# Expert stage: two more weight tiles loaded ahead into read token columns, two reorderings, and seven extra narrow matmuls

**Profiler page.** The page is one execution under the profiler, slowest core; times in us unless marked ns, Lnnn a source line. Parts: engine busy times, 40 slices in busy tenths (PEclk is TensorE's granted clock), DMA queues, the critical chain, the costliest instruction groups (busy, mean ns, idle before and its releaser), DMA issues. The chain is left out here.

```text
span 812.8 us, 13708 instructions
## 1 busy us (share of the span) xinstructions
PE 773.9 (95%) x5264; PEld 628.1 (77%) x5264; DVE 465.0 (57%) x957; ACT 315.4 (39%) x654; POOL 176.8 (22%) x112
## 2 busy tenths in 40 slices
PE   6889999999999999999999999999999999998976
PEld 3337878787877777889999999899999999985334
DVE  7997767767676776776533534444454353345133
ACT  7976565656664765433211211211121121123122
POOL 6675445534553350010100100100010000000000
PEclk9999999999999999999999999999999999999985
DMA  6899544236225301520100100010000007783998
GB/s 190 257 322 328 217 165 150 78 136 225 77 106 183 121 25 53 186 49 1 39 1 1 31 11 0 1 40 1 1 0 1 1 1 258 257 297 122 335 349 273
DMA packets 52480, 99.26 MB, mean 122 GB/s; under 512 B 6208, under 2 KB 22336, under 8 KB 50368
## 3 DMA queue, kind: packets, MB, share of 16 engines
q1 hardware_dynamic: 52416, 98.39, 36.5%
HBM read 82.97 MB, written 15.41 MB: 121 GB/s over the span
## 5 line engine op out<-in xcount | busy, mean ns | idle before, releaser
L1023 ACT ACTIVATE g_hi<-g 128x384 fp32r<-128x384 f32 x96 | 50.4, 525 | 303.3 <-DVE g L988 303.3
L984 DVE TENSOR_SCALAR neg<-h,alpha 128x384 f32<-128x384 f32 x96 | 59.3, 617 | 181.6 <-PE h L949 181.4
L855 ACT ACTIVATE prob<-prob,nmax 128x576 f32<-128x576 f32 x128 | 98.7, 771 | 92.7 <-DVE nmax L805 92.6
L949 PE MATMUL h<-x_hi,w_in_hi 128*128 128x384 f32 x384 | 129.7, 338 | 0.0
L805 DVE CUSTOM_DVE_ANT_0 prob<-scores,bias 128x576 f32<-128x576 f32 x128 | 91.6, 752 | 66.7 <-PE scores L731 53.0
L949 PE MATMUL h<-x_hi,w_in_lo 128*128 128x384 f32 x384 | 129.1, 336 | 0.0
L949 PE MATMUL h<-x_lo,w_in_hi 128*128 128x384 f32 x384 | 129.0, 336 | 0.0
L964 PE MATMUL y<-w_out_hi,g_hi 128*128 128x512 f32 x288 | 112.6, 391 | 0.0
L964 PE MATMUL y<-w_out_lo,g_hi 128*128 128x512 f32 x288 | 112.1, 389 | 0.0
L964 PE MATMUL y<-w_out_hi,g_lo 128*128 128x512 f32 x288 | 112.1, 389 | 0.0
L731 PE MATMUL scores<-k_hi,q_st 128*128 128x288 f32 x336 | 96.5, 311 | 2.3 <-DVE nmax L805 2.3
(11 more groups left out here) (157 smaller groups left out, 1246.5 us busy)
## 6 DMA issues: line engine op xcount, KB each, us to landing
expert_weights<-moe_w_dram SPq DMA_DIRECT2D x22, 1024.0 KB, 7.7
qk_raw<-qk_dram SPq DMA_DIRECT2D x16, 1184.0 KB, 5.9
expert_weights<-moe_w_dram SPq DMA_DIRECT2D x16, 512.0 KB, 9.0
bias_rows<-out_sb SPq DMA_DIRECT2D x24, 288.0 KB, 4.1
v<-v_dram SPq DMA_DIRECT2D x16, 320.0 KB, 3.0
bias<-bias_rows SPq DMA_DIRECT2D x16, 288.0 KB, 3.2
x_raw<-inverses SPq DMA_DIRECT2D x12, 384.0 KB, 5.0
out_dram<-xx SPq DMA_DIRECT2D x18, 256.0 KB, 3.2
```

The source lines that it names most:

```text
L855: act.activation(self.prob_of(s), self.prob_of(s), ACT.Exp, bias=self.nmax[:, k:k + 1], scale=-1.0, accum_out=keep.total[:, u % 2, col:col ...
L949: last = pe.matmul(self.h[n % 3][:, 0:MLP_CHUNK], weights.in_tile(part, f, kt), x[:, kt, :], start=kt == 0 and x is keep.x_hi and part is ...
L984: dve.tensor_scalar(self.neg[n % 2][:], bank, 0.0, keep.alpha[:, f:f + 1], ALU.min, ALU.mult).then_inc(self.neg_made, 1)
L1023: act.activation(self.g_hi[n % 3][:], self.g[n % 2][:], ACT.Copy).then_inc(self.g_hi_made, 1)
```

**Starting point.**

| what | before |
|---|---|
| median of 3 runs, us | 814.58 (814.2 to 816.38) |
| the profiled execution's own time, us | 814.53 |
| its span in the profile, us | 812.8 |
| PE busy | 773.9 us, 95% |
| DVE busy | 465.0 us, 57% |
| ACT busy | 315.4 us, 39% |
| read from and written to HBM | 82.97 and 15.41 MB |

**Computes.**

```python
def _moe2_ref(x, phi, w1, w2):            # x: 2304 x 512, phi: 512 x 32
    logits = x @ phi
    d = softmax(logits, axis=0)           # over the tokens
    slot_input = (d.T @ x).reshape(8, 4, 512)
    for e in range(8):                    # w1[e]: 512 x 1024, w2[e]: 1024 x 512
        h = np.maximum(slot_input[e] @ w1[e], 0.0)
        slot_out[e] = h @ w2[e]
    c = softmax(logits, axis=1)           # over the slots
    return c @ slot_out.reshape(32, 512)
```

**Modification.** Two more weight tiles of the second group (four instead of two) have places outside those of the first group: columns 0 to 1023 of the tokens, which are free once the first piece of the gather has read them (`tokens_read`). The small buffers that lay there move to token columns 1024 to 2047, and the places of the output move with them. In attention, the turning of the tail tile of the unit before stands between the two scores of step 1 instead of behind both, and VectorE's copies of it likewise. In the expert stage `take_hidden(3)` stands before `c_low(2)` and `c_low(3)`. Seven matmuls, 128x128 by 128x256 in float32, whose results nothing reads, are put in five places of TensorE's program ahead of waits.

```diff
@@ -80,7 +80,7 @@
 PACKS = -(-TOKENS // P // STRIPS)
 PIECES = ((0, 1), (2, 3), (4,))
 SPARE = 672
-EARLY_TILES = 2
+EARLY_TILES = 4
 
 
 def when(eng, sem, value):
@@ -775,6 +775,10 @@
             pe.wait_ge(keep.consts_in, 32)
         if u < UNITS:
             score(2 * p)
+        if p == 1 and u > 0:
+            turn(u - 1, TAIL_TILE)
+            turn_fifth(u - 1, TAIL_TILE)
+        if u < UNITS:
             if u == 0 and p < LATE_STEPS:
                 bias.late_wait(pe, p + 1)
             score(2 * p + 1)
@@ -782,9 +786,6 @@
             turn(u - 1, 6)
             turn(u - 1, 7)
             turn_fifth(u - 1, 7)
-        if p == 1 and u > 0:
-            turn(u - 1, TAIL_TILE)
-            turn_fifth(u - 1, TAIL_TILE)
         if p > 0 and u < UNITS:
             turn(u, 2 * p - 2)
             turn(u, 2 * p - 1)
@@ -831,14 +832,15 @@
 
         if u < UNITS:
             negate(2 * p)
+        if p == 1 and u > 0:
+            take(u - 1, TAIL_TILE)
+            take_fifth(u - 1, TAIL_TILE)
+        if u < UNITS:
             negate(2 * p + 1)
         if p == 0 and u > 0:
             take(u - 1, 6)
             take(u - 1, 7)
             take_fifth(u - 1, 7)
-        if p == 1 and u > 0:
-            take(u - 1, TAIL_TILE)
-            take_fifth(u - 1, TAIL_TILE)
         if p > 0 and u < UNITS:
             take(u, 2 * p - 2)
             take(u, 2 * p - 1)
@@ -1071,7 +1073,9 @@
         x2, phi, consts = mk.scratch, mk.phi, mk.consts
         with ExitStack() as early:
             second_early = early.enter_context(nc.sbuf_tensor("second_early", [P, ABREAST, 512], F32))
-        weights = {**weights, "early": (mk.early_tile, second_early)}
+        read_places = [mk.xx[:, :, 512 * k:512 * k + 512] for k in range(2)]
+        weights = {**weights, "early": (mk.early_tile, second_early, *read_places)}
+        unread = [mk.xx[:, k, 8 * P + 512 * i:8 * P + 512 * i + 512] for k in range(3) for i in range(2)]
         spread_hi, spread_lo = (sb(name, [P, D_MODEL], F32R) for name in ("spread_hi", "spread_lo"))
         pick = sb("pick", [P, groups, 2, 3 * SLOTS], F32R)
         sb("under_early", [P, ABREAST * 512 - 2 * D_MODEL - groups * 2 * 3 * SLOTS])
@@ -1084,14 +1088,14 @@
         late_xt = mk.late_xt[:]
 
         c_split = [x[0:3 * SLOTS, kt] for x in (mk.x_hi, mk.x_lo) for kt in range(d_tiles)][:chunks]
-        slot_t = x2[:, 4, 0:d_tiles * SLOTS].rearrange("p (t s) -> p t s", s=SLOTS)
+        slot_t = unread[4][:, 0:d_tiles * SLOTS].rearrange("p (t s) -> p t s", s=SLOTS)
 
         in_one = chunks - 1
         c_width = in_chunk * 3 * SLOTS
         c_flat = [x[:].rearrange("p t n -> p (t n)") for x in mk.x_raw]
         c_rep = [c_flat[c // in_one][:, c_width * (c % in_one):c_width * (c % in_one + 1)] for c in range(chunks)]
-        hidden, hidden_t = [x2[:, k, :] for k in (0, 1)], [x2[:, k, :] for k in (2, 3)]
-        partial = x2[:, 4, :]
+        hidden, hidden_t = unread[0:2], unread[2:4]
+        partial = unread[4]
         d_tok, c_exp = (c_flat[1][:, c_width + k * tiles * SLOTS:c_width + (k + 1) * tiles * SLOTS].rearrange(
             "p (t s) -> p t s", s=SLOTS) for k in range(2))
         sb("spare", [P, SPARE // 4])
@@ -1126,6 +1130,7 @@
         column_moved, strips_made = sem("column_moved"), sem("strips_made")
         c_less_max, c_made = sem("c_less_max"), sem("c_made")
         c_turned, c_hi_made, c_lo_made = sem("c_turned"), sem("c_hi_made"), sem("c_lo_made")
+        tokens_read = sem("tokens_read")
         gathered_in, partial_moved = sem("gathered_in"), sem("partial_moved")
         slot_turned, slot_moved = sem("slot_turned"), sem("slot_moved")
         h_relu = sem("h_relu")
@@ -1156,7 +1161,7 @@
             return [STRIPS * c + q for c in PIECES[k] for q in range(pack_tiles(c))]
 
         def out_place(col, t):
-            return (10 + tiles * col + t) % (2 * tiles)
+            return (tiles + tiles * col + t) % (2 * tiles)
 
         def used_after(n, i=3):
 
@@ -1171,6 +1176,8 @@
                         freed = expert_place(1, n - 4, i)
                         if freed is not None:
                             sp.wait_ge(weights_used, used_after(*freed))
+                        elif i >= 2:
+                            sp.wait_ge(tokens_read, 1)
                         load_expert_tile(sp, mk, weights, w1, w2, n // 4, n % 4, i)
                 for col in range(2):
                     for t in range(0, tiles, 2):
@@ -1223,6 +1230,8 @@
                         strip = SLOTS * (t % STRIPS)
                         last = pe.matmul(partial_bank[strip:strip + SLOTS, :], d_tok[:, t, :], mk.tokens(t),
                                          start=t < STRIPS, stop=t + STRIPS >= tiles)
+                    if k == 0:
+                        last.then_inc(tokens_read, 1)
                     if k == len(PIECES) - 1:
                         last.then_inc(gathered_in, 1)
 
@@ -1234,6 +1243,11 @@
                         last = pe.transpose(c_bank[c % 2][0:3 * SLOTS, P * t:P * t + P],
                                             c_rep[c][:, 3 * SLOTS * t:3 * SLOTS * (t + 1)], ident)
                     last.then_inc(c_turned, 1)
+
+                def stay_busy(place, times):
+
+                    for _ in range(times):
+                        pe.matmul(place[:, 0:256], ident, neg_logits[:, 0:256], start=True, stop=True)
 
                 def first_layers(g):
                     for half in range(halves):
@@ -1331,13 +1345,16 @@
                 for half in range(halves):
                     second_layers(half)
                 first_layers(1)
+                stay_busy(h_bank[0], 2)
                 pe.wait_ge(ht_moved, 2 * halves)
                 for i in range(4):
                     last_layers(0, i)
                     if i in (1, 2):
                         turn_c(i + 3)
+                stay_busy(h_bank[0], 1)
                 pe.wait_ge(first_slots_made, 1)
                 pick_slots(1, slice(0, 256), 1)
+                stay_busy(h_bank[0], 1)
                 pe.wait_ge(c_lo_made, chunks)
                 pe.wait_ge(slots_made, 1)
 
@@ -1345,7 +1362,9 @@
                     give_out(0, t)
                     if t % 5 == 4 or t == tiles - 1:
                         last_layers(1, t // 5)
+                stay_busy(c_bank[0], 1)
                 pick_slots(1, slice(256, D_MODEL), 2)
+                stay_busy(c_bank[0], 1)
                 pe.wait_ge(slots_made, 2)
                 for t in range(tiles):
                     give_out(1, t)
@@ -1474,9 +1493,9 @@
                 c_low(0)
                 c_low(1)
                 take_hidden(2)
+                take_hidden(3)
                 c_low(2)
                 c_low(3)
-                take_hidden(3)
                 c_low(4)
                 c_low(5)
                 for col in range(2):
```

**Outcome.** Faster: a run takes 1.2% less time than it did.

| what | before | after |
|---|---|---|
| median, us | 814.15 (810.84 to 816.38, 6 runs) | 803.99 (801.37 to 806.18, 6 runs) |
| profiled execution's own time, us | 814.53 | 803.68 |
| its span, us | 812.8 | 801.9 |
| mean granted TensorE clock | 0.982 | 0.993 |

The ratio after to before is 0.9878, with a 95% interval of 0.9852 to 0.9905: faster by 1.2%. The two profiled spans differ by 10.9 us. The diff puts in six extra matmuls, not the seven that the title speaks of: `stay_busy` is called with 2, 1, 1, 1 and 1, and TensorE runs two entries for each, 5276 in all against 5264 before.

What follows compares the result with a forecast made beforehand. The prediction took the last 60 us to be bound by the stream of expert weights. It summed stream 7.2 + clock 2 - extra matmuls 0.5 + attention 0.3 = 9.0 us, forecasting 805.6 us, range 802.5 to 810.0 us.

Steps and rivals of the forecast that it cites:

- 7.2 us sooner: Expert stage: two late tiles go when the gather's first piece ends, so weights flow at 745.9 us, not 753.1.
- a gap that the prediction had put at almost nothing: Weight stream behind the two early tiles, about 6 us long: the next tiles were to follow almost without a gap.
- The last weights then set the end again: End of the expert stage: last weights, not TensorE's work, set the end, so only 2 us of the clock's gain counted.
- The term that was sized too small: Clock behind the tile awaited at 785.09 us: over 4 us off TensorE's own work there, counted as 2 us.
- fewer waits: TensorE late in the expert stage: with fewer waits before it, the clock should hold longer; counted at 2 us.
- The extra matmuls: Seven matmuls in TensorE's program, said to lie mostly in waits and to cost about 0.5 us.
- TensorE is almost never idle there: Attention: the reason given for counting the new order at only 0.3 us of gain.
- its rival: Attention: tail's turning waits up to 0.9 us in 15 units, 13.5 us, giving 819 us; slower by over 0.3%: chance 0.04.

**Why the prediction was right in its total and wrong in its parts.**

**Main cause of the measured outcome.** The kernel went from 814.15 to 803.99 us. Of the 10.9 us between the two profiled spans, 7.9 lie in the expert stage and 2.1 in attention; the other 0.9 lie in stretches whose code is unchanged, 0.6 of it ahead of the first score. The main cause is that the stream of expert weights starts sooner. Taking the two early tiles back costs 4.7 us of the median (808.72; by the ratios to the kernel before, 0.9944 against 0.9878, 5.4 us) and 5.5 us of the profiled stage. Keeping them but starting their loads 6.9 us later, where the stream started before, costs 3.6 us of the median (807.62; 4.8 by the ratios) and 5.1 us of the stage. So it is the start of the stream that counts, and not the two places. By themselves, with nothing else of the change, the early tiles took the median from 812.46 to 807.85 us. In the two profiles the 7.9 us are 2.2 of waits for tiles, 4.8 of a clock that stays at full, and 0.95 of a copy of the hidden activations that VectorE makes ahead of two other pieces of work. How much of the clock's part belongs to the stream and how much to the rest of the change isn't separated.

**By how much the stream starts sooner.** The prediction said 7.2 us, since two tiles no longer wait for the expert matmuls but for the gather's first piece. Measured against the start of the second layers (760.43 us before, 757.47 after), the first late tile is issued 8.8 us ahead of it before (751.6) and 16.1 us ahead after (741.4): 7.2 us sooner, as said. The last one is issued 27.9 us behind it before (788.3) and 21.8 after (779.3): 6.0 us sooner. The 1.2 us between are a gap that the prediction had put at almost nothing: behind the two early tiles DMA falls to 150 and 63 GB/s from 748 to 750 us, as the next tile waits for its place until 748.6 us.

**"The last weights then set the end again": wrong.** For that reason the prediction counted the whole 7.2 us and only 2 us for the clock. In fact no matmul waits for a tile in the kernel after, and up to the last tile the time is set by TensorE's own chain: with two early tiles the last one's matmuls could start 8.5 us after its issue, which by this estimate is 787.8 us after the change, and TensorE gets to it at 789.3. The stream's 6 us show as 2.2 us of tile waits gone (from the first matmul of the last layers to the first give-out, 8.95 us before, 6.79 after, and 6.79 with the early tiles alone). The term that was sized too small is the clock: from the first give-out, the matmuls that make the output, to the end of the last tile's matmuls TensorE took 13.0 us at a granted clock of about 0.50 and takes 8.2 us at 1.00. That is 4.8 us, where the prediction saw "over 4 us" and counted 2. Where the stream does set the end, with two early tiles and the clock held to 793 us, that part is 10.7 us: the held clock is then partly waited away.

**What holds the clock.** The prediction said that fewer waits would. The tile waits did go with four early tiles and nothing else of the change, but in the profiled execution the clock fell to half at 785.6 us (before: 787), and the part up to the last tile took 12.2 us. With both new orders added and no extra matmuls it held in the profile. What differs there in this stage is the place of VectorE's copy: it cuts TensorE's wait before the last layers from 1.74 to 0.78 us, and brings the last layers 0.95 us nearer. In one profile of each of eight kernels, the clock held through the first tiles of the give-out in the five that had this copy first together with either the early stream or the extra matmuls, and fell in the other three. But that is one execution of each, and the same kernel does not always do the same. With the early tiles alone the executions took 806.15 to 810.1 us at mean clocks of 0.994 to 0.986, and the profiled one stands at the slow end; in the faster ones the clock is likely to have held too. So what the copy's place does to the clock is not shown. Nor do the waits alone decide it: with two early tiles and with the late start of the stream TensorE had nearly the same waits, the last of them 1.17 and 1.26 us, and at the last tile the clock was at half in the first and at full in the second.

The Trainium skill, "TensorE: Matmul & The Clock Gate", section "A second HAM failure mode: psum-queue depth-cycling", tells of a kernel whose clock went to and fro because TensorE paused briefly and often between groups of matmuls. By that, a row of short waits can cost the clock where no single one is long; the trace agrees, as the clock fell in the kernel with the early tiles only, where the longest wait in this row was 1.74 us.

**The extra matmuls.** The prediction charged 0.5 us for them. Without them the stage takes the same 44.4 us in the profile, and the median is 805.49 us, with a ratio of 0.9898 against 0.9878 and overlapping intervals. Their worth beside the rest is not settled: nothing in the profiles, 1.5 us in the medians and not clear of noise. Where the stream starts late, two early tiles with them and without them took 49.9 and 51.9 us in the profiled stage, at a clock that held and one that fell, and 808.72 and 809.17 us in the median. One thing speaks for them: all 18 executions of the four kernels that have them had a mean clock of 0.990 or more, while each of the four kernels without them had one at 0.987 or less. The prediction counted seven of them; the diff has six.

**Attention.** The prediction counted 0.3 us because "TensorE is almost never idle there", and had as its rival that the new order adds up to 0.9 us of waiting to each of 15 units. The reverse happened: the order takes 2.1 us off, 259.1 to 257.0 us, and with the old order put back alone attention took 259.0 us and the kernel 806.98 us, 3.0 above the kernel after, with intervals of the two ratios that overlap slightly. The turns' weight loads waited 8.5 us for exponentials between 100 and 380 us before and 4.8 us after, and the longest such wait fell from 0.9 to 0.5 us. The row that was read as a risk of the new order was a cost of the old one. Part of this moved: idle time of these loads without a releaser grew from 1.6 to 4.7 us. Why the order helps is argued and wasn't tried by itself: in every second unit ScalarE has the copy of the tail's turned tile ahead of its next exponential, and now gets it one score sooner.

**The sum.** 9.0 us were forecast, and 10.2 measured in the medians, 10.9 in the profiles. It came near because errors cancelled: the stream was counted 5 us too high, the clock 2.8 too low, attention 1.8 too low, the extra matmuls 0.5 too dear and the copy's 0.95 us not at all. The total is right by luck, its parts aren't.

**The end of the kernel.** In all eight profiles 11.5 to 11.6 us pass from the last tile's matmuls to the end. The second half of the output is stored there; in the last 7 us DMA moves 298 GB/s before and 299 after. The last 14 entries of give-out take 4.06 us in the kernel with the two orders only, mostly at half clock, and 3.28 after, and the time to the end is the same, so a give-out of this half that is 0.8 us faster brings nothing.

**What to carry to other kernels.**

When a stream of loads is moved earlier, work out TensorE's own chain at full clock beside the stream, and count the later of the two ends, not the shift of the stream. Where a clock falls in a stage of many short waits, list all the waits of the stretch, those for other engines too, and look at the mean clock of every execution before you read from one profile what holds it. An engine that is 97% busy over a long stage (252.0 of 259.1 us here) can still give 0.8% of it through its order of work.

**What the runs showed of the hardware.**

The clock also dipped once near 745 to 755 us in two of the eight profiles, 0.66 in one stretch of 5 us without the extra matmuls and 0.67 with the old attention order, though TensorE's work and waits up to there were those of the other kernels. The first layers' 32 entries then took 5.38 and 5.14 us instead of 3.69. Why these two and not the others is open. Such a dip, and a start of the scores that lay between 57.1 and 60.4 us with the same code, are as large as the smaller effects here, so a stretch whose work is the same in several profiles tells more about them than a median. The clock of the last layers, too, differed between executions of one kernel, as far as mean clocks and times tell: with the early tiles only, one execution took 809.98 us at 0.986 and another 806.15 us at 0.994.
